# Attention with a memory, then two mixtures: scores of two heads in the two row halves of the array, small VectorE operations removed, and a new order of the first loads

**Profile.** One profiled execution on the slowest core, in us unless ns is written; L12 is line 12 of the kernel. 1 busy time (PEld: TensorE's weight loads), 2 busy tenths in 40 slices (PEclk: granted clock), 3 DMA queues, 4 the chain that ended last, 5 costly groups with the idle time before them and its releaser, 6 DMA issues.

```text
span 715.9 us, 11263 instructions
## 1 busy us (share of the span) xinstructions
PE 701.8 (98%) x4278; PEld 645.9 (90%) x4278; DVE 416.2 (58%) x811; ACT 279.5 (39%) x657; POOL 232.1 (32%) x255
## 2 busy tenths in 40 slices
PE   6999999899999999999999999999999999999998
PEld 6788888799998999999989989899899898998986
DVE  5888878887755212277664665346664266661532
ACT  4667657776633222255522324112433034240210
POOL 1566495865740000055440333102422004340000
PEclk8999999999999999999999999999999999999999
DMA  6542432322001000011210023100122001111002
GB/s 172 156 114 80 119 90 68 107 57 57 20 1 60 1 1 0 1 60 60 60 60 1 0 74 103 59 0 0 59 88 88 0 0 59 60 57 44 15 0 73
DMA packets 44340, 37.99 MB, mean 53 GB/s; under 512 B 32912, under 2 KB 33936, under 8 KB 44304
## 3 DMA queue, kind: packets, MB, share of 16 engines
q1 hardware_dynamic: 42672, 36.18, 17.1%
q10 hardware_dynamic: 1632, 1.34, 0.6%
HBM read 35.15 MB, written 2.36 MB: 52 GB/s over the span
## 4 chain that ended last, share of the span: by engine, by line
PE 94%; DVE 2%; DMA 1%; ACT 1%; ACTq 0%; POOL 0%; SPq 0%; issue 0%
PE ps L1603 27%; PE ps L1564 25%; PE ps L1529 9%; PE ps L1544 7%; PE ps L1344 6%; PE ps L1352 4%; PE ps L1401 4%; PE ps L1448 4%; PE ps L1424 3%; PE ps L1294 1%; PE ps L1437 1%; DMA stage<-in_moe_w_out_dram 1%; PE ps L1332 1%; DVE ht_lo L975 1%; PE ps L1404 0%; ACT acc L727 0%
## 5 line engine op out<-in xcount | busy, mean ns | idle before, releaser
L1603 PE MATMUL ps<-ht_lo,ht_hi 128*128 128x512 f32 x288 | 112.2, 390 | 0.0
L1603 PE MATMUL ps<-ht_hi,ht_lo 128*128 128x512 f32 x288 | 112.2, 390 | 0.0
L1603 PE MATMUL ps<-ht_hi 128*128 128x512 f32 x288 | 112.0, 389 | 0.0
L680 POOL TENSOR_TENSOR wb_hi_too<-stage 128x512 f32<-128x512 f32 x8 | 10.4, 1298 | 245.2 <-PE ps L1564 124.9
L727 ACT ACTIVATE ht_lo_too<-ps 128x256 f32<-128x256 f32 (+1 forms) x32 | 13.1, 410 | 135.2 <-PE ps L1564 135.2
L1250 DVE SCALAR_TENSOR_TENSOR acc<-ps,dpe,acc 128x512 f32<-128x512 f32 x27 | 20.2, 750 | 76.3 <-PE ps L1603 76.3
L1603 PEld LDWEIGHTS ps<-ht_hi 128*128 128x128 f32 x288 | 54.1, 188 | 11.3
L1603 PEld LDWEIGHTS ps<-ht_hi,ht_lo 128*128 128x128 f32 x288 | 54.1, 188 | 10.9
L1603 PEld LDWEIGHTS ps<-ht_lo,ht_hi 128*128 128x128 f32 x288 | 54.1, 188 | 10.6
L727 ACT ACTIVATE ht_hi<-ps 128x384 fp32r<-128x384 f32 (+5 forms) x128 | 55.1, 454 | 21.5 <-PE ps L1424 18.0
L1220 DVE SCALAR_TENSOR_TENSOR ht_lo<-ht_lo_too,ht_hi 128x256 fp32r<-128x256 f32 (+1 forms) x96 | 53.2, 581 | 17.5 <-ACT ht_hi L944 16.3
(11 more groups left out here) (223 smaller groups left out, 1921.7 us busy)
## 6 DMA issues: line engine op xcount, KB each, us to landing
stage<-in_moe_w_dram SPq DMA_DIRECT2D x47, 512.0 KB, 3.7
q_sb<-in_q_dram SPq DMA_DIRECT2D x16, 128.0 KB, 2.4
v_sb<-in_v_dram SPq DMA_DIRECT2D x16, 128.0 KB, 2.7
out_dram<-acc SPq DMA_DIRECT2D x8, 256.0 KB, 2.0
k_sb<-in_k_dram SPq DMA_DIRECT2D x14, 128.0 KB, 2.3
stage<-in_moe_w_out_dram SPq DMA_DIRECT2D x3, 512.0 KB, 4.2
stage<-in_moe_w_dram ACTq DMA_DIRECT2D x1, 512.0 KB, 6.1
z_sb<-in_z_prev_dram SPq DMA_DIRECT2D x8, 64.0 KB, 3.4
```

Source lines behind the costliest of these rows:

```text
L1603: i_ = pe.matmul(ps[:, 4 + m % 4, :], ht[x][:, at:at + P], x2b[y][:, ff * 512:(ff + 1) * 512], start=i == 0 and (x, y) == PASSES[0], stop= ...
```

**Old kernel.**

| | before |
|---|---|
| median of 3 runs | 719.11 us |
| the profiled execution: its own time | 717.84 us |
| its span in the trace | 715.9 us |
| TensorE (PE) busy | 701.8 us, 98% |
| VectorE (DVE) busy | 416.2 us, 58% |
| ScalarE (ACT) busy | 279.5 us, 39% |
| GpSimd (POOL) busy | 232.1 us, 32% |
| granted clock of TensorE, mean | 0.995 |

**Reference program.**

```python
# q, k, v: (2, 8, 576, 64); M_prev (2, 8, 64, 64); z_prev (2, 8, 64); beta (8,)
scores = scale * q @ k.T                       # causal, -1e9 above the diagonal
a = exp(scores - scores.max(-1)); a /= a.sum(-1) + 1e-9
local = a @ v
q_p = phi(q)                                   # phi(x) = where(x > 0, x, exp(x) - 1) + 1
mem_out = (q_p @ M_prev) / (q_p @ z_prev + 1e-6)
g = 1 / (1 + exp(-beta))                       # per head
x = g * mem_out + (1 - g) * local              # -> (1152, 512)
x = (((x @ w1) * (x @ w2)) @ w3) @ w_out       # d_ff 1024, d_model 512
p = domain_probs / (domain_probs.sum(-1) + 1e-9)
out = sum over 4 experts e of p[:, e] * (relu(x @ moe2_w1[e]) @ moe2_w2[e])
```

**Patch.**

- The scores of a step come in five groups. Groups 0 to 3 hold 128 queries of both heads: one matmul contracts rows 0 to 63 (head 0) and the next rows 64 to 127 (head 1), each into a PSUM bank of its own, with 128 * (g + 1) keys. The last group is the old tile of 64 queries of both heads. One maximum covers both tiles of a group, and the evictions of the transposes cover both too: 7 in place of 12 a step on each of ScalarE and VectorE.
- Queries are no longer spread block diagonally: one copy in place of two on ScalarE, one rest in place of two on VectorE.
- VectorE no longer adds the two epsilons by operations of their own (GpSimd writes each into an extra column, and the sums run over it), nor multiplies by the gate (GpSimd scales M_prev by it); GpSimd makes the gate but for its reciprocal, and two of the four rests of w_out.
- w_out is loaded to space of its own instead of through the two staging buffers. The sync engine's queue waits until the first q and the first chunk of w3 have landed before it issues the later loads.
- Of the eight `b_piece` units the first five keep their PSUM bank, and the last three go to banks 0 to 2. The wait for all eight products ahead of `gated` becomes a wait per bank.
- The hand-written orders of all five engines are new.

```diff
+    GROUPS = ((0, 1), (2, 3), (4, 5), (6, 7), (8,))
+    def tile_width(i):
+        return P * (i // 2 + 1) if i < NT - 1 else S
...
-        return (0, 512, 1024, 0, 512, 1024, 0, 1024, SPLIT)[i]
+        return (0, 512, 512, 1024, 0, 512, 512, 1024, SPLIT)[i]
...
+        def b_bank(u):
+            return W_BANK if u < FT - 3 else u - (FT - 3)
...
+            def first_landed():
+                sp.wait_ge(ld_q, 64)
+                sp.wait_ge(ld_stage[0], 16)
...
             def load_w_out(c):
-                if c == 1:
-                    sp.wait_ge(w3_done, 2)
-                else:
-                    sp.wait_ge(wb_lo, c - 1)
-                load_stage(1 - c % 2, wo_v[c])
+                sp.dma_start(wo_pair(c), wo_v[c]).then_inc(ld_wo[c], 16)
...
-            load_q(0); load_beta(); load_z(0); load_m(0); load_w_out(1); load_w_out(2); load_q(1); load_w_out(3)
-            load_k(1); load_w3(1); load_w3(2); load_z(1); load_v(0); load_w1(0); load_q(2); load_k(2); load_w3(3)
+            load_q(0); load_z(0); load_beta(); load_m(0); first_landed(); load_w_out(1); load_w_out(2); load_v(0)
+            load_w_out(3); load_z(1); load_w3(1); load_q(1); load_k(1); load_w3(2); load_w1(0); load_w3(4); load_q(2)
...
-            def q_part(n, a):
+            def q_part(n):
                 act.wait_ge(qT_done, n + 1)
-                if n == 0 and a == 0:
-                    act.wait_ge(q_zeroed, 1)
-                r = slice(a * D, (a + 1) * D)
-                copy(qT[0][r, :, a, :], tokens(q_bank(n), r).rearrange("p (i r) -> p i r", r=D), SCALE)\
-                    .then_inc(q_hi, 1)
+                copy(qT[0], blocks_of(q_bank(n)), SCALE).then_inc(q_hi, 1)
...
             def phi_norm(n):
...
-                dve.wait_ge(norm_step, 3 * n + 1)
-                dve.tensor_scalar(norm_eps[:, :], norm[:, :], 1e-6, None, ALU.add).then_inc(norm_step, 1)
-                dve.wait_ge(norm_step, 3 * n + 2)
-                dve.reciprocal(norm_rec[:, :], norm_eps[:, :]).then_inc(norm_step, 1)
...
-                                  gate[:, 2 * hp:2 * hp + 2].unsqueeze(1).to_broadcast([P, QT, 2]), ALU.mult)\
-                    .then_inc(norminv_made, 1)
+                dve.reciprocal(norminv[:, :], norm_eps[:, :]).then_inc(norminv_made, 1)
...
-            def maxima(n, i):
-                dve.wait_ge(s_done, tiles(n, i))
-                w = (i + 1) * D
-                dve.tensor_reduce(negmax[:, i:i + 1], ps_flat[:, score_place(i):score_place(i) + w], AX.X, ALU.max,
-                                  negate=True).then_inc(max_done, 1)
+            def maxima(n, g):
+                i, last = GROUPS[g][0], GROUPS[g][-1]
+                dve.wait_ge(s_done, tiles(n, last))
...
+                    group = ps_flat[:, at:at + 2 * (score_place(last) - at)].rearrange("p (a n) -> p a n", a=2)[:, :, 0:w]
+                dve.tensor_reduce(negmax[:, i:last + 1], group, AX.X, ALU.max, negate=True).then_inc(max_done, 1)
...
-            def scores(n, i):
+            def scores(n, g):
...
-                for k0, k1 in pieces:
-                    for x, y in PASSES:
-                        pe.matmul(ps_flat[:, at + k0:at + k1], qT[x][:, i].rearrange("p a r -> p (a r)"),
-                                  kT[y][:, k0:k1], start=(x, y) == PASSES[0],
-                                  stop=(x, y) == (0, 0) and k1 != w)
+                heads = [slice(a * D, (a + 1) * D) for a in range(2)]
+                i = GROUPS[g][0]
+                w, both = tile_width(i), i < NT - 1
+                c = slice(i // 2 * P, i // 2 * P + P)
+                for x, y in PASSES:
+                    first, last = (x, y) == PASSES[0], (x, y) == (0, 0)
+                    if both:
+                        for a, r in enumerate(heads):
+                            at = score_place(i + a)
+                            pe.matmul(ps_flat[:, at:at + w], qT[x][r, c], kT[y][r, 0:w], start=first, stop=False)
+                    else:
+                        at = score_place(i)
+                        for k0, k1 in ((0, SPLIT), (SPLIT, w)):
+                            pe.matmul(ps_flat[:, at + k0:at + k1], qT[x][:, 4 * P:], kT[y][:, k0:k1], start=first,
+                                      stop=last and k1 != w)
```

More of the change, by code:

```diff
@@ L56, in blocks, with parts, evicted, maxima_made @@
         return i // 2 + 1
[L58 to L65, removed]
+    def parts(g):
+        return ((0, g + 1),) if g < 3 else ((0, 3), (3, g + 1))
+    PARTS = sum(len(parts(g)) for g in range(len(GROUPS)))
+    def evicted(n, g=len(GROUPS) - 1, part=-1):
+        every = sum(len(parts(t)) for t in range(g))
+        return PARTS * n + every + (len(parts(g)) if part < 0 else part + 1)
+    def maxima_made(n, g):
+        return len(GROUPS) * n + g + 1
     def score_place(i):
-        return (0, 512, 1024, 0, 512, 1024, 0, 1024, SPLIT)[i]
+        return (0, 512, 512, 1024, 0, 512, 512, 1024, SPLIT)[i]
     SUMS = ((0, 4), (4, 7), (7, NT))
@@ L147, in carve @@
             return few[:, at:at + w]
-        negmax, rowsum, rowsum_eps, rowinv = [carve(i * 16, NT) for i in range(4)]
-        norm, norm_eps, norm_rec, norminv = [carve(64 + i * 16, 2 * QT) for i in range(4)]
+        negmax, rowsum_eps, rowinv = [carve(i * 16, NT) for i in range(3)]
+        norm_eps, norminv = [carve(48 + i * 16, 2 * QT) for i in range(2)]
+        rowsum = carve(80, 2 * NT).rearrange("p (i e) -> p i e", e=2)
         beta_sb = sb("beta_sb", [P, H], fp32)
@@ L179, in tokens, with blocks_of @@
             return ps_flat[rows, bank * 512:bank * 512 + S]
+        def blocks_of(bank):
+            return ps_flat[:, bank * 512:bank * 512 + QT * P]
         def attended(rows):
@@ L215, in memory_attention_two_moe_kernel @@
         ld_stage = [sem("ld_stage0"), sem("ld_stage1")]
+        ld_wo = [sem(f"ld_wo{c}") for c in range(4)]
+        wo_lo = [sem(f"s_wo{c}_lo") for c in range(4)]
         const_made = sem("const_made")
+        eps_made = sem("eps_made")
+        m_gated = sem("m_gated")
         ident_made = sem("ident_made")
@@ L377, in memory_attention_two_moe_kernel @@
                 ((256, P),), ((384, P),), ((512, D), (S + 256, D)), ((S + 320, P),), ((S + 448, P),))
-        BEFORE = (6, 10)
+        wo_raw = [w32[c % 2][:, c // 2 * 1024:(c // 2 + 1) * 1024] for c in range(4)]
+        BEFORE = (4, 8)
         def buffer_of(g):
@@ L636, in w1_chunk @@
                     pool.wait_ge(w_done, FT - 1)
+                if c == 0:
+                    for s in wo_lo:
+                        pool.wait_ge(s, 1)
                 w = slice(c * 1024, (c + 1) * 1024)
@@ L640, in w1_chunk, with gate_sum, gate_shares @@
                 pool.tensor_tensor(wa[1][:, w], stage[1][:, :], f(wa[0][:, w]), ALU.subtract).then_inc(wa_lo, 1)
+            def gate_sum():
+                pool.wait_ge(gexp_made, 1)
+                pool.tensor_scalar(gden[:, :], gexp[:, :], 1.0, None, ALU.add).then_inc(gate_step, 1)
+            def gate_shares():
+                pool.wait_ge(gate_step, 2)
+                pool.tensor_scalar(gate_rest[:, :], gate[:, :], -1.0, 1.0, ALU.mult, ALU.add).then_inc(gate_step, 1)
+                pool.wait_ge(gate_step, 3)
+                for pair, g in ((gate_pair, gate), (rest_pair, gate_rest)):
+                    heads = g[:, :].rearrange("p (h a) -> p h a", a=2)
+                    for a in range(2):
+                        r = slice(a * D, (a + 1) * D)
+                        pool.tensor_copy(pair[r, :], heads[r, :, a]).then_inc(gate_made, 1)
+                pool.wait_ge(gate_made, 4)
             def zero_memory():
@@ L653, in _ @@
[L653 to L657, removed]
@@ L1024, in w_out_rest @@
                 w = slice(c * 1024, (c + 1) * 1024)
-                rest(wb[1][:, w], stage[1 - c % 2][:, :], wb[0][:, w]).then_inc(wb_lo, 1)
+                rest(wb[1][:, w], wo_raw[c], wb[0][:, w]).then_inc(wo_lo[c], 1)
             def w_rest(m):
@@ L1049, in invert_rowsums, with prob_rest @@
                 dve.wait_ge(exp_done, tiles(n, SUMS[g][1] - 1))
-                dve.tensor_scalar(rowsum_eps[:, c], rowsum[:, c], EPS_A, None, ALU.add).then_inc(rowsum_step, 1)
+                if n == 0 and g == 0:
+                    dve.wait_ge(eps_made, 1)
+                dve.tensor_reduce(rowsum_eps[:, c], rowsum[:, c], AX.X, ALU.add).then_inc(rowsum_step, 1)
                 dve.wait_ge(rowsum_step, len(SUMS) * n + g + 1)
                 dve.reciprocal(rowinv[:, c], rowsum_eps[:, c]).then_inc(rowinv_made, 1)
-            def prob_rest(n, i, part):
-                dve.wait_ge(pt_hi, evicted(n, i, part if i == 8 else -1))
-                rest(prob_home(1, i, part), prob_place(i, part), prob_home(0, i, part)).then_inc(pt_lo, 1)
+            def prob_rest(n, g, part):
+                dve.wait_ge(pt_hi, evicted(n, g, part if g == 4 else -1))
+                rest(prob_home(1, g, part), prob_place(g, part), prob_home(0, g, part)).then_inc(pt_lo, 1)
             def sum_rows(n, a):
```

(88 more changed lines are left out.)

497 lines of the change are left out of this document (217 added, 280 removed).

**Outcome.** The kernel now needs 0.65% less time.

The changed kernel takes 714.54 us (median of 4, 714.02 to 714.62) beside 719.15 us (median of 4, 718.66 to 719.33) for the kernel before: a ratio of 0.9935, 95% interval 0.9918 to 0.9953. That is 4.6 us less, where 14 were forecast. The execution that the page shows has a span of 712.7 us beside 715.9 us; the profiled execution of before, 717.84 us, was 1.3 us faster than the median of its kernel, so the traces differ by 3.2 us and not by 4.6.

The account below looks back on a forecast made before the run. Up to about 220 us TensorE was taken to set the time nearly everywhere. From 719.1 us, 8 for scores, 4.5 for the start and 1.5 for VectorE waits came off, giving 705 us, range 697 to 715.

Parts of the forecast that it names:

- The gross gain of the scores: Scores: two heads' matmuls side by side stream 5568 columns instead of 8640, 1.4 us less a step, 11 us in eight.
- the deduction for changing between half and whole array: Scores and recall: 3 us taken off for array changes and more recall matmuls, leaving 8 us of 11.
- 4 to 5 us at the start: First 36 us: loads without staging buffers and half of the rests on GpSimd save 4 to 5 us, counted as 4.5.
- 1.5 us from fewer waits for VectorE: Shorter VectorE work ends fewer waits; with the per-bank waits near 217 us, this saves 1.5 us.
- The strongest way to the other side: Scores: halves in turn, 0.35 us more a step; waits for maxima and exponentials eat start's gain; 722 us; slower: 0.08.

**Why the prediction was right in direction and wrong in size.**

**Main cause.** The kernel became 4.6 us faster because the scores of two heads run side by side in the two row halves of the array. With those matmuls alone replaced by whole-array ones of the same width, one head after the other (each then adds up both heads, and the work behind it stays the same), the changed kernel took 719.09 us instead of 714.54 us, the time of the kernel before (ratio 1.0007, interval 0.9997 to 1.0016). By these medians the halves earn 4.5 us, and everything else in the change, losses and gains together, nets to about nothing; the one profiled execution of each kernel puts it at 5.2 us earned and 2.0 us lost elsewhere (spans of 717.9, 712.7 and 715.9 us). It stayed far from the 14 us of the forecast because the changes between half and whole array cost 8.8 us where 3 us were taken off, and because the start gave 0.4 us where 4.5 us were counted.

**The gross gain of the scores was sized right.** The prediction counted 1.4 us less a step, 11 us in eight, if the halves overlapped. They do: the second half adds 2 to 4 ns behind the first. By the trace a step's scores took 4.84 us before and 4.41 us after, of which 1.10 us is switching (next paragraph): without it 3.31 us, 1.53 us less a step, 12.2 us in eight. The Trainium skill states the overlap (TensorE: Matmul & The Clock Gate, Part 3: Packing small matmuls — row/col tiling), with about 4 ns between starts; the trace agrees.

**The step that failed first: the deduction for changing between half and whole array.** "I take off 3 us for the changes between half and whole array and for more matmuls in the recall" was far too little: the two measured 8.8 us and 1.6 us. In each of the 32 groups the first pair of half matmuls takes 145 to 217 ns more than the next pair, and the first mask matmul, back in the whole array, 162 ns instead of 72. Set against whole-array matmuls of the same columns, passes are 2.66 us a step instead of 1.93 us, and the eight masks 0.87 us instead of 0.51 us: 1.10 us a step, 8.8 us in eight. In the timeline it is the weight load: between matmuls of one kind the next load runs behind the matmul in progress; at a switch the loader sat idle for 0.35 us in the group shown, until that matmul was nearly through. Three kernels stand in line: with no switch 708.9 us (less 2.7 us for masks that only this one has, 706.2), with 32 each way 714.5 us, with the same matmuls ordered so that there are 64 each way 722.9 us, 8.3 us from one to the next. The start's granted clock differs between them, but behind the start stage, where it is full in all three, the steps are still 7.1 and 7.4 us apart for 28 groups. The Trainium skill has the rule (TensorEngine Tiling (Array Packing), Key Properties): changing the tiling mode, and not just the tile, drains the engine. The trace is in line with it, at about 0.27 us for in and out together. The recall's 16 more matmuls add 1.6 us, idle time among it, from 9.4 to 11.0 us in all. Of the 12.2 us, 1.8 us are left where 8 us were forecast.

**The step that failed second: 4 to 5 us at the start.** By the end of the start stage, where the transposes of the second chunk of w3 begin, the changed kernel is 0.4 us ahead (28.37 us beside 28.76). The prediction took the share of loads and rests on the chain for time that would go. But the first chunk of w_out is issued at 3.97 us and lands 6.9 us later in both kernels, and passes through ScalarE and VectorE in both. In the changed kernel it even comes out later: ScalarE is idle for 0.95 us for the load of beta, then busy from 9.6 to 13.2 us, and takes w_out's high part at 11.49 us beside 10.90; VectorE ends the rest at 14.03 us beside 13.22. The first product with w3 begins at 14.18 us beside 13.87. The new grouping also brought a new wait: a group of scores shares a PSUM bank with the group before it, so TensorE stood 4.2 us in all for ScalarE's exponentials, 3.3 us of it in step 0, where before it stood 2.6 us once for VectorE's rests. How much of this hangs on ScalarE's new order, with beta ahead of the scores, was not tried. The wait of the load queue alone was taken out: without it the kernel took 715.78 us, 1.2 us more, a difference that is likely but not settled.

**Third: 1.5 us from fewer waits for VectorE.** Behind the start stage and up to the gated product, TensorE's idle time that VectorE ended fell by more than that, from 3.7 to 1.5 us, the gaps of 0.65 and 0.85 us ahead of the gated product among it. But waits for exponentials (0.9 us), for a late k (0.5 us) and for GpSimd (0.5 us) came in their place, 1.9 us where 0.4 us were before, so that the idle time as a whole went from 4.4 to 3.9 us. VectorE itself is 25 us shorter: where TensorE is full, its own time counts. No kernel was run with the VectorE part alone.

**The strongest way to the other side came true in part.** It had two conditions. The halves do not run in turn; with the heads in turn its price of 0.35 us a step was right (5.22 us instead of 4.84 us measured), and the time was 719.1 us, not 722. But the other condition, that larger groups make TensorE wait for exponentials and eat the gain of the start, is what step 0 shows: 3.3 us of such waits, and a start that gave 0.4 us. That the gain would have come without these waits is not shown.

What stays open is small by the traces. Between the start stage and the gated product, the changed kernel is 2.5 us shorter (189.2 us beside 191.7): scores and masks went from 33.9 to 30.8 us, the products with w3, w1 and w2 from 75.9 to 74.9 us and idle time from 4.4 to 3.9 us; the recall went from 9.0 to 10.1 us without its idle time, the products with v from 27.3 to 28.0 us and the transposes from 41.1 to 41.7 us. Why the products with v take longer was not tried, nor where the further 1.4 us lie by which the medians differ more than the two profiled executions.

**What to carry to other kernels.**

Two matmuls on half the rows each do share the array's time, but count the entries and exits: here one entry and exit cost about as much as a whole-array matmul of 512 columns streams (0.27 beside 0.23 us). Against the same matmuls in the whole array, one head after the other, three passes with their masks gained 0.05 us at 128 columns and 0.39 us at 512. So put as many half-array matmuls as the banks allow between two switches (not tried here), and compare the price with the columns saved per switch, not in the total. A wait at the start that is taken away is worth only the time to the next thing that is late: here a wait of 2.6 us went, and the start became 0.4 us shorter. And when work is regrouped, look at which banks two neighbouring groups share: that is where a new wait can come from.

**What the runs showed of the hardware.**

A weight load for 64 rows is hardly shorter than one for 128: 183 to 186 ns beside 188 ns. A matmul of 64 to 256 columns adds 110 to 120 ns in the second and third of its passes, whatever its width, so narrow tiles save little: in the kernel before, tiles of 64 and of 192 keys cost 112 and 114 ns in such a pass. From 12 to 25 us the mean granted clock was 0.74 before, 0.87 after and 1.00 in the kernel without switches; 0.74 and 0.87 are means of a stretch at the lower of the two levels (1.2 GHz) and the rest at the upper (2.4 GHz). In all of them TensorE had been idle for 1.5 us or more ahead of a matmul of step 0 in the stretch, so that alone doesn't tell them apart; what does was not tried. The start stage of the kernel at 1.00 was 1.9 us shorter than that at 0.87.
